# Attention and two MLPs on one core: two sets of four score banks for the first four tiles, first pair's loads and splits by groups of 256 queries, fewer warming products

## The edit

Scores of tiles 0 to 3 go to banks 0 to 3 and 4 to 7 in turn, so that tiles 1 to 3 don't wait for the minimum of the tile just before; tile 4's scores come before the first transpose, which now waits for `max_done` of tile 3. The first pair's queries are loaded in eight parts (head, queries before or after 256, half of the partitions); `k`'s first head and one part of the queries are issued by ScalarE's queue, the rest by SyncE's. Sum, hi and lo of the first pair are made by groups of 256 queries: group (head 0, first) by VectorE and ScalarE at the start, (1, first) and (0, second) by GpSimd, (1, second) by VectorE and ScalarE in steps 5 and 6. GpSimd's work for the second pair starts two steps later. The warming products are 18 instead of 36 at the start, 3 within the scores of tiles 1 to 3, 2 instead of 4 a step from step 4 on. The last 64 queries of a head are now the tail for both heads.

```diff
@@ -127,8 +131,12 @@
-        def score_banks():
-            return ps[:, 0:4, 0:PIECE]
+        def bank_set(tile):
+            return 4 * (tile % 2) if tile < LATE else 0
+        def score_banks(tile):
+            return ps[:, bank_set(tile):bank_set(tile) + 4, 0:PIECE]
...
@@ -190,10 +198,21 @@
-        TAILS = [slice(NQ - D, NQ), slice(0, D)]
-        FIRST = [slice(0, P), slice(P, NQ)]
+        TAIL_Q = slice(NQ - D, NQ)
+        GROUP_Q = [slice(0, 2 * P), slice(2 * P, 4 * P)]
+        LOAD_Q = [slice(0, 2 * P), slice(2 * P, NQ)]
+        def first_raw(hh):
+            return (q_raw, q_first)[hh]
+        def first_in(engine, hh, g):
+            for half in range(2):
+                engine.wait_ge(q1_in[hh, g, half], 16)
+        def first_st(part, hh, g):
+            c = hh * NQ + g * 2 * P
+            return q_st[:, 0, part, c:c + 2 * P]
...
@@ -215,13 +234,16 @@
-            qB = q_first[:, :, :]
-            sp.dma_start(k_raw[0][:, 0, :], k[0, 0]).then_inc(k_in[0], 16)
-            sp.dma_start(q_raw[0:D, :, :], q[0, 0:D]).then_inc(q_twice[0], 16)
-            sp.dma_start(q_raw[D:P, :, :], q[0, 0:D]).then_inc(q_twice[1], 16)
+            def load_first_q(hh, g, half):
+                c = LOAD_Q[g]
+                sp.dma_start(first_raw(hh)[half * D:half * D + D, :, c], q[0, hh * D:hh * D + D, :, c])\
+                    .then_inc(q1_in[hh, g, half], 16)
+            load_first_q(0, 0, 0)
             sp.dma_start(k_raw[0][:, 1, :], k[0, 1]).then_inc(k_in[1], 16)
-            sp.dma_start(qB[0:D], q[0, D:P]).then_inc(q_twice[2], 16)
-            sp.dma_start(qB[D:P], q[0, D:P]).then_inc(q_twice[3], 16)
+            for hh, g in [(1, 0), (0, 1), (1, 1)]:
+                for half in range(2):
+                    load_first_q(hh, g, half)
...
@@ -238,7 +260,9 @@
                 if n == 1:
-                    sp.wait_ge(q_first_sum, 2)
+                    for g in range(2):
+                        sp.wait_ge(q1_lo[0, g], 1)
+                    sp.wait_ge(q_first_tail, 1)
                 else:
...
@@ -296,27 +320,26 @@
-            def first_pair_B():
-                raw = q_first[:, :, :]
-                c = slice(NQ, QW)
-                pool.wait_ge(q_twice[2], 16)
-                pool.wait_ge(q_twice[3], 16)
-                pool.tensor_tensor(raw[:, 0, :], raw[:, 0, :], raw[:, 1, :], ALU.add).then_inc(qB_sum, 1)
-                pool.wait_ge(qB_sum, 1)
-                pool.tensor_scalar(q_st[:, 0, 0, c], raw[:, 0, :], 1.0, 1.0, ALU.mult, ALU.mult).then_inc(qB_hi, 1)
-                pool.tensor_scalar(q_tail[:, 0, 1, :], raw[:, 0, TAILS[1]], 1.0, 1.0, ALU.mult, ALU.mult)\
+            def first_pair(hh, g):
+                raw, c = first_raw(hh), GROUP_Q[g]
+                first_in(pool, hh, g)
+                pool.tensor_tensor(raw[:, 0, c], raw[:, 0, c], raw[:, 1, c], ALU.add).then_inc(q1_sum[hh, g], 1)
+                pool.wait_ge(q1_sum[hh, g], 1)
+                pool.tensor_scalar(first_st(0, hh, g), raw[:, 0, c], 1.0, 1.0, ALU.mult, ALU.mult).then_inc(q1_hi[hh, g], 1)
+                pool.wait_ge(q1_hi[hh, g], 1)
+                pool.tensor_tensor(first_st(1, hh, g), raw[:, 0, c], first_st(0, hh, g).bitcast(F32), ALU.subtract)\
+                    .then_inc(q1_lo[hh, g], 1)
+            def first_tail(hh):
+                raw = first_raw(hh)
+                first_in(pool, hh, 1)
+                pool.tensor_tensor(q_tail[:, 0, hh, :], raw[:, 0, TAIL_Q], raw[:, 1, TAIL_Q], ALU.add)\
                     .then_inc(q_first_tail, 1)
-                pool.wait_ge(qB_hi, 1)
-                pool.tensor_tensor(q_st[:, 0, 1, c], raw[:, 0, :], q_st[:, 0, 0, c].bitcast(F32), ALU.subtract)\
-                    .then_inc(qB_lo, 1)
...
                 pool.wait_ge(q_in, 16 * n)
-                if n == 1:
-                    pool.wait_ge(q_first_lo, 2)
-                    pool.wait_ge(q_first_tail, 2)
-                else:
+                if n >= 2:
                     pool.wait_ge(q_tailed, 64 * (n - 1))
...
@@ -363,25 +386,29 @@
-            first_pair_B()
+            first_pair(1, 0)
+            first_pair(0, 1)
+            first_tail(0)
+            first_tail(1)
             for step in range(TILES + 2):
...
                 if n + 1 < NPAIR:
-                    if t == 0:
+                    turn = t - 2 if n == 0 else t
+                    if turn == 0:
                         sum_q(n + 1)
...
+                    if turn == 6:
                         lo_of_k(n + 1, 1)
...
@@ -396,16 +423,17 @@
         def _(act):
+            act.dma_start(k_raw[0][:, 0, :], k[0, 0]).then_inc(k_in[0], 16)
+            act.dma_start(q_raw[D:P, :, LOAD_Q[0]], q[0, 0:D, :, LOAD_Q[0]]).then_inc(q1_in[0, 0, 1], 16)
             act.preload_act_table_set("natural_log_exp_and_others")
...
-            def first_q_hi(part):
-                c = FIRST[part]
-                act.wait_ge(q_first_sum, part + 1)
-                act.copy(q_st[:, 0, 0, c], q_sum[:, c]).then_inc(q_first_hi, 1)
+            def first_q_hi(hh, g):
+                act.wait_ge(q1_sum[hh, g], 1)
+                act.copy(first_st(0, hh, g), first_raw(hh)[:, 0, GROUP_Q[g]]).then_inc(q1_hi[hh, g], 1)
...
@@ -443,17 +473,17 @@
+            first_q_hi(0, 0)
             first_k_hi(0)
-            first_q_hi(0)
-            first_q_hi(1)
+            first_k_hi(1)
             for step in range(STEPS):
                 n, t = divmod(step, PT)
+                if step == 6:
+                    first_q_hi(1, 1)
                 if 0 <= step - LATE < TILES:
...
                     exp(step - 1)
-                if step == 0:
-                    first_k_hi(1)
                 if t == 2 and n >= 2:
...
@@ -528,17 +558,15 @@
-            def first_q_sum(part):
-                c = FIRST[part]
-                dve.wait_ge(q_twice[0], 16)
-                dve.wait_ge(q_twice[1], 16)
-                dve.tensor_tensor(q_sum[:, c], q_raw[:, 0, c], q_raw[:, 1, c], ALU.add).then_inc(q_first_sum, 1)
-            def first_q_lo(part):
-                c = FIRST[part]
-                dve.wait_ge(q_first_hi, part + 1)
-                dve.tensor_tensor(q_st[:, 0, 1, c], q_sum[:, c], q_st[:, 0, 0, c].bitcast(F32), ALU.subtract)\
-                    .then_inc(q_first_lo, 1)
+            def first_q_sum(hh, g):
+                raw, c = first_raw(hh), GROUP_Q[g]
+                first_in(dve, hh, g)
+                dve.tensor_tensor(raw[:, 0, c], raw[:, 0, c], raw[:, 1, c], ALU.add).then_inc(q1_sum[hh, g], 1)
+            def first_q_lo(hh, g):
+                dve.wait_ge(q1_hi[hh, g], 1)
+                dve.tensor_tensor(first_st(1, hh, g), first_raw(hh)[:, 0, GROUP_Q[g]], first_st(0, hh, g).bitcast(F32),
+                                  ALU.subtract).then_inc(q1_lo[hh, g], 1)
...
@@ -578,22 +606,25 @@
+            first_q_sum(0, 0)
+            first_q_lo(0, 0)
             first_k_lo(0)
-            first_q_sum(0)
-            first_q_sum(1)
-            first_q_lo(0)
-            first_q_lo(1)
-            dve.tensor_copy(q_tail[:, 0, 0, :], q_sum[:, TAILS[0]]).then_inc(q_first_tail, 1)
             for step in range(STEPS):
-                if 0 <= step - LATE < TILES:
+                if 0 <= step - LATE < TILES and step != LATE:
                     copy_of_first(step - LATE)
...
                     reciprocal(step - 2)
+                if step == 6:
+                    first_q_lo(1, 1)
                 if step < TILES:
...
                     first_k_lo(1)
+                if step == LATE:
+                    copy_of_first(0)
+                if step == 5:
+                    first_q_sum(1, 1)
                 if group_ended(step) is not None and step < STEPS - 1:
...
@@ -674,25 +705,24 @@
-            for _ in range(36):
+            for _ in range(18):
                 pe.transpose(ps[:, 7, 0:P], ident[:, :], ident[:, :])
-            def keep_warm():
-                for _ in range(4):
-                    pe.matmul(ps[:, 7, 0:P], ident[:, :], ident[:, :], start=True, stop=True)
+            def keep_warm(count, bank, c):
+                for _ in range(count):
+                    last = pe.matmul(ps[:, bank, c:c + P], ident[:, :], ident[:, :], start=True, stop=True)
+                return last
...
                 n, t = divmod(tile, PT)
-                if tile == 1:
-                    pe.wait_ge(q_first_lo, 2)
                 if t == 0:
...
                         pe.wait_ge(k_first_lo, 1)
-                        pe.wait_ge(q_first_lo, 1)
+                        pe.wait_ge(q1_lo[0, 0], 1)
                     else:
...
@@ -700,11 +730,17 @@
                         pe.wait_ge(k_first_lo, 2)
-                        pe.wait_ge(qB_lo, 1)
+                        pe.wait_ge(q1_lo[1, 0], 1)
                     else:
                         pe.wait_ge(k_split, 4 * n)
-                if tile >= 1:
+                if n == 0 and t in (5, 7):
+                    pe.wait_ge(q1_lo[PLACE[t][1], 1], 1)
```

(56 more changed lines are left out.)

## What the kernel has to compute

```python
q_pool = q.reshape(B, H, S // 2, 2, D).mean(axis=3)
scores = scale * np.matmul(q_pool, k.transpose(0, 1, 3, 2))
scores = scores - np.max(scores, axis=-1, keepdims=True)
attn = np.exp(scores)
attn = attn / (np.sum(attn, axis=-1, keepdims=True) + 1e-09)
x = np.matmul(attn, v)            # then reshaped to 1152 x 512
h = x @ w_in;  g = np.maximum(0.01 * h, h);  x = g @ w_out
h = x @ w_in2; g = h * np.tanh(log1p(exp(h)));  x = g @ w_out2
```

## Baseline

| what | value |
|---|---|
| median of 3 runs | 630.03 us (629.6 to 632.15) |
| the profiled execution's own time | 629.76 us |
| its span in the profile | 628.0 us |
| TensorE (PE) busy | 617.9 us, 98% of the span |
| VectorE (DVE) busy | 438.8 us, 70% |
| ScalarE (ACT) busy | 314.3 us, 50% |
| GpSimd (POOL) busy | 245.8 us, 39% |
| chain that ended last, by engine | PE 91%, DVE 5%, DMA 1%, issue 1%, POOL 1%, ACT 1% |
| TensorE waiting in the first 60 us | 1.5 us for `ident`, 1.3 us for `q_st` of L311, 0.8 us for `prob` of L554, 0.2 us for `pT` |
| granted TensorE clock | 1.00 in every slice |

### Its profile

How to read it: one execution, slowest core, us unless ns; L and a number is a source line. 1 busy time by engine, 2 the same in 40 slices (tenths; PEclk the granted TensorE clock), 3 DMA queues, 4 the chain that set the end, 5 groups by cost and what they waited for, 6 DMA issues and landing times.

```text
span 628.0 us, 12916 instructions
## 1 busy us (share of the span) xinstructions
PE 617.9 (98%) x5172; PEld 552.2 (88%) x5172; DVE 438.8 (70%) x878; ACT 314.3 (50%) x595; POOL 245.8 (39%) x203
## 2 busy tenths in 40 slices
PE   7999999999999999999999999999999999999997
PEld 7866666666666789999999999999999999999997
DVE  4788888888888457734333343349999988888886
ACT  3677777777778624212111133345555644545452
POOL 3877877878779479500000036654100000000000
PEclk9999999999999999999999999999999999999999
DMA  8724426336313035400000014331000100001001
GB/s 275 221 75 147 109 99 184 81 115 186 76 53 94 11 112 190 135 2 1 1 1 1 0 34 134 113 123 34 1 1 2 51 0 2 2 0 51 1 2 51
DMA packets 18604, 43.43 MB, mean 69 GB/s; under 512 B 4080, under 2 KB 5616, under 8 KB 18544
## 3 DMA queue, kind: packets, MB, share of 16 engines
q1 hardware_dynamic: 18544, 42.61, 22.7%
HBM read 31.52 MB, written 2.36 MB: 54 GB/s over the span
## 4 chain that ended last, share of the span: by engine, by line
PE 91%; DVE 5%; DMA 1%; issue 1%; POOL 1%; ACT 1%; SPq 0%; DVEq 0%; ACTq 0%; POOLq 0%
PE ps L785 31%; PE ps L814 29%; PE ps L762 13%; PE ps L728 9%; PE ps L744 8%; PE ps L718 1%; DVE numer L624 1%; DMA q_first<-in_q_dram 1%; PE ps L683 1%; DVE numer L622 1%; DVE expo L640 1%; DVE denom L637 1%; DVE g_lo L630 1%; DVE g_raw L646 0%; DVE numer L643 0%
## 5 line engine op out<-in xcount | busy, mean ns | idle before, releaser
L785 PE MATMUL ps<-x_hi,w_st 128*128 128x384 f32 x768 | 213.3, 339 | 0.0
L814 PE MATMUL ps<-g_hi,w_st 128*128 128x384 f32 x768 | 210.5, 335 | 1.8 <-DVE x_lo L652 1.2
L363 POOL TENSOR_TENSOR w_st<-w_raw,w_st 128x512 fp32r<-128x512 f32 x64 | 89.7, 1428 | 141.4 <-ACT w_st L444 141.4
L814 PEld LDWEIGHTS ps<-g_hi,w_st 128*128 128x128 f32 x768 | 140.1, 188 | 2.8 <-issue 1.5
L785 PEld LDWEIGHTS ps<-x_hi,w_st 128*128 128x128 f32 x768 | 140.5, 188 | 0.9 <-issue 0.7
L785 PE MATMUL ps<-x_lo,w_st 128*128 128x384 f32 x384 | 129.9, 338 | 0.0
L814 PE MATMUL ps<-g_lo,w_st 128*128 128x384 f32 x384 | 128.6, 335 | 0.0
L357 POOL TENSOR_SCALAR prob<-prob,recip 128x1152 f32<-128x1152 f32 x72 | 88.6, 1232 | 39.5 <-DVE recip L572 39.0
L554 DVE TENSOR_SCALAR_CACHE_REDUCE prob<-ps 128x1152 f32<-128x1152 f32 x72 | 97.7, 1357 | 5.6 <-PE ps L728 3.4
L603 DVE TENSOR_TENSOR g_raw<-ps,g_raw 128x384 f32<-128x384 f32 x48 | 26.7, 555 | 102.8 <-ACT g_raw L468 102.8
L413 ACT ACTIVATE prob<-prob,negmax 128x1152 f32<-128x1152 f32 x72 | 91.4, 1269 | 5.7 <-DVE prob L554 5.7
(11 more groups left out here) (59 smaller groups left out, 592.4 us busy)
## 6 DMA issues: line engine op xcount, KB each, us to landing
w_raw<-in_w_dram SPq DMA_DIRECT2D x32, 512.0 KB, 3.5
q_st<-q_raw SPq DMA_DIRECT2D x28, 288.0 KB, 4.8
v_all<-in_v_dram SPq DMA_DIRECT2D x16, 288.0 KB, 3.3
q_raw<-in_q_dram SPq DMA_DIRECT2D x7, 576.0 KB, 4.0
k_even<-in_k_dram SPq DMA_DIRECT2D x8, 288.0 KB, 4.2
k_odd<-in_k_dram SPq DMA_DIRECT2D x8, 288.0 KB, 5.0
out_dram<-y_out SPq DMA_DIRECT2D x12, 192.0 KB, 2.0
q_raw<-in_q_dram SPq DMA_DIRECT2D x2, 288.0 KB, 4.2
```

The source lines that it names most:

```text
L363: pool.tensor_tensor(w_slot(1, u % NF, c.start, c.stop), w_raw[:, u % NR, c], w_slot(0, u % NF, c.start, c.stop).bitcast(F32), ALU.subtrac ...
L785: last = pe.matmul(up_bank(u), w_slot(a, ft, kt * P, kt * P + P), (x_hi, x_lo)[b][:, kt, tokens(bk)], start=(kt == 0 and n == 0), stop=(kt ...
L814: last = pe.matmul(down_bank(dt), w_slot(a, ft, DM + dt * P, DM + dt * P + P), (g_hi, g_lo)[b][:, u % NG, :], start=(ft == 0 and n == 0), ...
```

## Timing with the edit

About level: a run takes 0.29% less time than it did.

The changed kernel takes 628.76 us (median of 20 runs) against 630.3 us before (20 runs). The ratio is 0.9971, with a 95% interval of 0.9963 to 0.9978: a small gain, clear of noise, of 1.4 to 2.3 us; the two medians themselves differ by 1.54 us. The profiled execution took 628.76 us, its span is 626.8 us. TensorE is busy 613.6 us of it (617.9 before), VectorE 447.0 us (438.8 before). The chain that ended last is still TensorE's for 89% (91% before).

What follows compares the result with a forecast made beforehand. The prediction took TensorE to bound the kernel (617.9 us busy of 628.0). Its terms 2.4 + 0.5 - 0.6 gave a 2.3 us gain, 630.0 - 2.3 = 627.7 us, with a range from 625.6 to 630.3 us.

Steps and rivals of the forecast that it cites:

- within 0.5%: Whole kernel: time within 0.5% of before, chance 0.63, against 0.28 for faster and 0.09 for slower by over 0.5%.
- TensorE bounds the kernel: Whole kernel: TensorE busy 617.9 of 628.0 us, so a start gain stays unless later waits eat it.
- GpSimd's wait goes and VectorE's key split takes its place: First tiles: tile 2 no longer waits for GpSimd until 14.25 us; the second head's key split (1.49 us) comes instead.
- Copy, transposes and copy then come in series: After minimum 4: these precede minimum 5, at about 21.1 us instead of 23.5, some 2.4 us gained.
- The last query group's sum and split in VectorE's steps 5 and 6: VectorE, steps 5 and 6: the work moved there costs about 0.5 us, entered as 0.6 in the sum.
- Halving the warming products: From tile 5 on: removes about 0.13 us a tile from 2.65, 0.5 us in four tiles.
- The way to the other side: First tiles and tile 9: TensorE's clock falls after idling, GpSimd's later second-pair splits delay tile 9; about 632 us.
- The clock itself: Around the first tiles: with fewer warming products TensorE idles over 2 us and its granted clock falls.
- 2.4 + 0.5 - 0.6: Whole gain: minimum 5's lead plus halved warming minus the last query group's work, 2.3 us kept to the end.

## Looking back

### Why the prediction was right

The prediction said 627.7 us for 630.0 before, a gain of 2.3 us. Measured were 628.76 us, 1.1 us above that; the gain against the kernel before is 0.22 to 0.37% (1.4 to 2.3 us), and "within 0.5%", which had the highest chance, is what came. In the one profiled execution of each, the first product of the MLPs starts 1.14 us earlier. The mechanism came as forecast, two terms of the sum did not, and part of the agreement in size is luck, as told below.

A tile is 128 queries of one head; its minimum is VectorE's pass over its scores in PSUM, and the start of that pass tells how far the kernel has come. The lead is how much earlier it starts in the changed kernel's trace than in that of the kernel before.

**The main cause.** Two sets of score banks together with the earlier splits end the turn-taking of product and minimum in the first tiles. In the traces the minimum of tile 4 starts at 17.62 us instead of 20.83 us, 3.21 us earlier; of that 2.05 us are lost again by tile 9, and 1.16 us are carried by a TensorE without gaps to the end. Neither half did it alone: with the splits by groups but one set of banks, at full TensorE speed, the ratio to before was 0.9995 (0.9985 to 1.0005), and with the two sets but the old splits 1.0018 and, with more warming, 1.0002 (0.9990 to 1.0013), 0.2 us below before in the executions whose mean granted clock was 0.999 or 1.00. With both, and the warming products back at their old number, it was 0.9969 (0.9957 to 0.9981), so the fewer warming products are not part of the gain.

One thing stays open: what the splits alone would bring in the old order of tile 4. All these kernels compute tile 4's scores ahead of the first transpose. With one set of banks that isn't needed, and it cost 0.85 us there (the minima of tiles 3 and 5 lay 6.47 us apart, before 5.62 us). The kernel with the splits alone and the old order was not run. Two estimates add that 0.85 us to what the splits alone did: 0.56 us behind at tile 9 in the trace gives a gain of 0.3 us; the measured gain of 0.3 us (from -0.3 to 0.9) gives 1.2 us, which would be most of the changed kernel's 1.8 us (0.29%). What is shown is that in the new order the second set adds the gain (0.9969 against 0.9995, both with all warming products), and that without the earlier splits it adds none.

Point by point:

- *TensorE bounds the kernel, so a lead at the start is kept.* Right. The lead at tile 9 is 1.16 us, and the first MLP product, 176 us later, starts 1.14 us earlier.
- *GpSimd's wait goes and VectorE's key split takes its place; minima 0, 2, 3 and 4 at 9.4, 14.2, 15.9 and 17.3 us.* Right: 9.60, 14.22, 16.07 and 17.62 us, and tile 2's scores wait for the key split (0.48 us).
- *Copy, transposes and copy then come in series, minimum 5 at 21.1 us, a lead of 2.4 us.* Right: 21.38 us, a lead of 2.12 us. Putting tile 4's scores ahead of the first transpose makes minimum 4 to minimum 5 last 3.76 us, against 2.67 us before. The same 3.75 to 3.78 us came in the traces of all six other kernels that had that order, two of them with a single set of banks. It is the largest single loss, 1.09 us.
- *The last query group's sum and split in VectorE's steps 5 and 6 cost 0.5 us* (0.6 in the sum). Right in this trace, with luck: the sum took 0.86 us and the split 0.41 us, and the lead shrank by 0.58 us. In the four other kernels with the same work at the same place, minimum 5 to minimum 6 took 2.80, 2.80, 2.95 and 3.53 us, against 2.66 us before, so a cost of 0.14 to 0.87 us. The sum is twice the 0.42 us that the same shape took at 5.46 us; GpSimd was at work beside the slower one and not beside the faster. The Trainium skill, "GPSIMD Engine Reference", section 8 "Key points", says that GpSimd shares its SBUF interfaces with VectorE and contends with VectorE's instructions that have two inputs in SBUF. The trace agrees with 0.42 against 0.86 us, though no run here varied that alone.
- *Halving the warming products is worth 0.5 us in four tiles (0.13 us a tile).* This step failed. Minima 6 to 7 and 7 to 8 took 2.60 and 2.52 us instead of 2.65, together 0.18 us; with the warming products back they took 2.60 and 2.70 us, so only the second owes its time to the smaller number. The start of tile 6's minimum waited for VectorE and tile 9's scores for a DMA. And fewer products at the start cost something in exchange, below.
- *The way to the other side: the clock falls, and tile 9 waits for the second pair's parts.* Both happened, at a small price, and the forecast put them at nothing in the sum. Tile 9's scores waited 0.78 us for the moves to `q_st`, and the lead fell from 1.72 to 1.16 us. The forecast blamed GpSimd's later turn. In the trace GpSimd takes up that work only when the second pair's queries land (16.17 us, before 14.12 us), whose load is issued 5.25 us later (12.48 against 7.23 us); the moves go out 3.17 us later (22.06 against 18.89 us) and then travel behind 1.5 MB of weights. With the weights loaded later, the moves landed in 4.5 us instead of 7.4 us and minimum 8 to minimum 9 took 2.61 us instead of 3.18 us, with GpSimd's parts as late as in the changed kernel. That kernel's time, 0.9964 (0.9950 to 0.9978) of before, can't be told from the changed kernel's. The wait is on the edge, too: no other kernel's trace has it, not even those with the weights in the same place.
- *The clock itself.* TensorE idled 2.12 us before tile 0, and tile 0's scores then took 1.85 us until the minimum could start, against 1.10 us before (8.17 to 9.27 us); the recorded clock says 1.00 all the same (see the last section). With 36 warming products at the start the changed kernel needed 1.10 us again, with either number of bank sets. So the first tile was 0.75 us slower; in exchange its products began at 7.75 us, with 36 warming products at 7.95 us. The measured times with 18 and with 36 can't be told apart (0.9971 and 0.9969).

So the sum of 2.3 us was 2.4 + 0.5 - 0.6 as forecast; in the traces it was 2.12 - 0.58 + 0.18 - 0.56 = 1.16 us. The missing terms are the warming (0.18 instead of 0.5) and tile 9's wait (0.56 instead of nothing). A single trace doesn't settle the difference between these 1.16 us and the 1.4 to 2.3 us of all executions. The first minimum starts between 9.05 and 10.47 us over the eight traces, in large part by when the loads land (VectorE's first sum of the queries begins between 5.08 and 6.04 us in the five kernels with the new loads). And the kernel before doesn't always run as in its trace, which has a granted clock of 1.00: of its 51 executions beside the experiments, on two chips, 25 had a mean granted clock of 0.997 and took 631.12 and 631.32 us (medians), 26 had 0.999 or 1.00 and took 630.40 and 630.05 us. The changed kernel took 628.43 us at 0.997 and 628.76 us at 0.999 or 1.00 (nine executions each). No kept trace shows where the kernel before spends that microsecond.

### What to carry to other kernels

A second set of banks paid here only with the operands of the next tiles ready; take the two together, and price them at the first tile whose start the rest of the kernel inherits, not at the tile where the lead is largest (3.21 us became 1.16 us here). When a buffer's reuse or a late small piece of work moves, follow the transfers that wait for it: a load issued 5 us later came with a wait of the second pair's first tile that cost 0.56 us in one trace. Price filler work by what the engine waits for in that stage: halving it here gave 0.18 us instead of 0.5, and halving it ahead of the first real products left their tile 0.75 us slower.

### What the runs showed of the hardware

- The recorded clock can miss a slow stretch. Twelve products of one tile took 1.04 to 1.07 us at a granted clock of 1.00 and 1.81 us at 0.50 (the lower of the two levels, 1.2 GHz), seen in the kernel with two sets and old splits. In the changed kernel's first tile (1.85 us from the start of its products to its minimum), and in the first three tiles of the one-set kernel with few warming products (1.81 us each), the durations are those of the lower level while the record says 1.00, as in this window of the one-set kernel, from 8 to 9 us:

```profile
8.00:9.00 1.00, 1.00 (x10) 0.83 (x8) 0.00 (x0) 0.00 (x0) 0.92 (x2) 1.00 0.19 45
```

  The Trainium skill, "TensorE: Matmul & The Clock Gate", section "Seeing it yourself", warns that clock events in traces have been seen to be unreliable; the trace agrees, with 1.81 us at a recorded 1.00. Durations of a known group of products are the better witness.
- What TensorE had done before the slow products: 18 warming products and then 1.74 to 3.00 us idle ahead of tile 0 (three kernels, all slow); 36 and then 0 to 1.3 us idle (five kernels, the one before among them, all at full speed in tile 0). Later, 3.96 us idle ahead of tile 2 gave a clock of 0.50 in that tile, and after 2.16 us idle it fell about 1 us after the products had begun again.
- VectorE's sum of two inputs in SBUF ended soon after GpSimd's instruction, whenever it had begun. The 128x256 sum between minima 5 and 6 took 0.42, 0.42, 0.42, 0.86 and 1.16 us in five kernels. GpSimd was normalising a tile each time, as here in the changed kernel, with 0.11, 0.11, 0.12, 0.59 and 0.88 us of that left when the sum began, and the sum ended 0.27 to 0.32 us after it in all five:

```profile
22.01 1.24 POOL L380 TENSOR_SCALAR prob<-prob,recip 128x1152 f32<-128x1152 f32 x1
```
